# Experts' first layer: weights read from the quarter's buffer at a register's address instead of from copies

### Which function is being tuned?

```python
def _moe_ref(x, modality_id, w_gate, modality_bias, w1, w2):
    ...
    e_idx = np.argmax(logits, axis=1)
    ...
    for e in range(E):                      # E = 8
        mask = e_idx == e
        ...
        h = np.maximum(x[mask] @ w1[e], 0.0)          # 384 -> 1024
        out[mask] = gate_w[mask, None] * (h @ w2[e])  # 1024 -> 384
```

### What was edited?

The copies, their two ways of being made and their semaphores are gone. The first layer's products take their weights from `wbuf` at `e * (4 * PC) + at`, where `e` is in a register of TensorE and `at` takes 12 values (each high weight block is read for two products). The slot's expert is loaded to a register one slot ahead and kept for the second layer. TensorE itself now waits for the split of a quarter's weights, at the first slot of a quarter.

```diff
-        LAST_BY_DVE = [13, 13, 13, 16]
...
-        def copy_of_w1(n):
-
-            if n % 3 < 2:
-                return w1s[:, n % 3, :]
-            return wbuf[:, n // NSLOT % 2, NP * PC:(NP + 1) * PC].bitcast(fp16)
...
-            sp.wait_ge(eid_ok, 1)
-            for n in range(NQ * NSLOT):
-                if not copied_by_dve(n):
-                    copy_w1(n)
...
-            copy_w1(0)
-            copy_w1(1)
             columns(0)
             columns(1)
             for qq in range(NQ):
@@
-                    if n + 2 < NQ * NSLOT and copied_by_dve(n + 2):
-                        copy_w1(n + 2)
...
-            def hidden(qq, s):
+            def hidden(qq, s, e):
 
                 n = qq * NSLOT + s
                 if qq == 0:
                     pe.wait_ge(st_ok, s + 1)
-                if copied_by_dve(n):
-                    pe.wait_ge(ws_ok, copies_by_dve(n))
-                else:
-                    pe.wait_ge(ws_in[n % 3], 16 * copies_by_dma(n))
+                if s == 0:
+                    pe.wait_ge(wlow_ok, 2 * NP * (qq + 1))
                 need(pe, h_ok, n - 1)
-                w1 = copy_of_w1(n)
+                w1 = wbuf[:, qq % 2, :].bitcast(fp16)
                 for fc in range(FC):
                     for i, (kc, x, y) in enumerate([(kc, 0, y) for kc in range(KC) for y in (0, 1)] + [(kc, 1, 0) for kc in range(KC)]):
                         at = x * PC + kc * FQ + fc * P
-                        last = nc.tensor.matmul(psum[:, n % 2, fc * P:fc * P + P], w1[:, at:at + P],
+                        last = nc.tensor.matmul(psum[:, n % 2, fc * P:fc * P + P], w1[:, bass.ds(e * (4 * PC) + at, P)],
                                                 xT16[:, s, y, kc * P:kc * P + P], start=(i == 0), stop=(i == 3 * KC - 1))
                 last.then_inc(h_mm, 1)
...
-            hidden(0, 0)
+            e = expert(0)
+            hidden(0, 0, e)
             for qq in range(NQ):
                 for s in range(NSLOT):
                     if qq == 0 and s + 2 < NSLOT:
                         columns(s + 2)
-                    e = expert(s)
+                    after = expert((s + 1) % NSLOT)
                     if s + 1 < NSLOT:
-                        hidden(qq, s + 1)
+                        hidden(qq, s + 1, after)
                     elif qq < NQ - 1:
-                        hidden(qq + 1, 0)
+                        hidden(qq + 1, 0, after)
                     output(qq, s, e)
+                    e = after
```

More of the change, by code:

```diff
@@ L325, in delta_moe_kernel @@
         wss_ok = sem("wss_ok")
-        ws_ok = sem("ws_ok")
-        ws_in = [sem(f"ws_in{i}") for i in range(3)]
         wss_mm = sem("wss_mm")
@@ L741, in step @@
                                      zrow.unsqueeze(1).to_broadcast([P, z - a, DM])).then_inc(zero_in, 16)
[L743 to L750, removed]
             run_attention("SP", step)
@@ L1328, in hidden_low @@
                                                ALU.max, ALU.subtract).then_inc(h_ok, 1)
[L1330 to L1337, removed]
             def add(n):
```

### Where does the old version spend its time?

The page is one execution under the profiler, slowest core; times in us unless marked ns, Lnnn a source line. Parts: engine busy times, 40 slices in busy tenths (PEclk is TensorE's granted clock), DMA queues, the critical chain, the costliest instruction groups (busy, mean ns, idle before and its releaser), DMA issues.

```text
span 970.2 us, 27405 instructions
## 1 busy us (share of the span) xinstructions
PE 861.1 (89%) x9700; PEld 626.3 (65%) x9700; DVE 640.0 (66%) x1592; ACT 479.8 (49%) x1064; POOL 266.5 (27%) x652
## 2 busy tenths in 40 slices
PE   3348999899898993699999999999999999999998
PEld 2237888888887883587877767767454545454544
DVE  5857888879888877789879889768524242424232
ACT  3254676676676664478367376346423232323212
POOL 2445567878888734000000000010110101010000
PEclk9558999999999997799999999999999999999999
DMA  9889898877665521785276384785110101010000
GB/s 190 249 150 291 182 217 178 186 153 145 126 124 104 116 63 57 246 296 194 93 227 234 111 264 172 190 284 222 50 55 11 57 9 57 8 57 8 24 9 33
DMA packets 260269, 132.01 MB, mean 136 GB/s; under 512 B 183056, under 2 KB 248080, under 8 KB 259632
## 3 DMA queue, kind: packets, MB, share of 16 engines
q1 hardware_dynamic: 181264, 73.12, 28.9%
q10 hardware_dynamic: 75808, 47.79, 17.6%
q0 software_dynamic: 3072, 9.44, 3.2%
HBM read 74.35 MB, written 31.59 MB: 109 GB/s over the span
## 4 chain that ended last, share of the span: by engine, by line
PE 47%; DVE 17%; DMA 10%; issue 8%; POOL 8%; SPq 3%; DVEq 3%; ACT 3%; ACTq 0%; POOLq 0%
PE psum L1770 22%; PE psum L1789 7%; PE psum L1705 4%; PE psum L1718 4%; DVE arena L1256 3%; DMA inverses<-arena 3%; DVE arena L1337 2%; DMA arena<-arena 2%; DVE arena L1186 2%; DVE arena L1349 2%; DMA arena<-inverses 2%; POOL arena L573 2%; POOL arena L576 2%; PE psum L1509 1%; DVE arena L1327 1%
## 5 line engine op out<-in xcount | busy, mean ns | idle before, releaser
L1770 PE MATMUL psum<-arena 128*128 128x512 f16 x972 | 212.4, 379 | 0.4 <-DVE arena L1400 0.4
L1770 PEld LDWEIGHTS psum<-arena 128*128 128x128 f16 x972 | 95.1, 98 | 112.4 <-DVE arena L1400 0.8
L1705 PE MATMUL psum<-arena 128*128 128x128 f16 x2232 | 146.8, 220 | 12.1 <-DVE arena L1337 3.8
L1705 PEld LDWEIGHTS psum<-arena 128*128 128x128 f16 x2232 | 133.1, 99 | 32.4 <-issue 10.7
L841 POOL DMA_INDIRECT arena<-y_sorted,arena x24 | 22.8, 949 | 458.0 <-DMA y_sorted<-arena 253.1
L1718 PE MATMUL psum<-arena 128*128 x744 | 141.8, 327 | 3.4 <-DVE arena L1327 3.0
L1448 DVE SCALAR_TENSOR_TENSOR arena<-psum,arena 128x512 f32<-128x512 f32 x36 | 27.0, 751 | 141.7 <-PE psum L1770 141.7
L1718 PEld LDWEIGHTS psum<-arena 128*128 128x128 f16 x744 | 68.5, 98 | 36.7 <-issue 5.8
L1045 ACT ACTIVATE arena<-psum 128x256 f16<-128x256 f32 x124 | 47.3, 381 | 89.8 <-PE psum L1705 87.8
L1256 DVE SCALAR_TENSOR_TENSOR arena<-arena 128x384 f16<-128x384 f32 x128 | 74.8, 625 | 5.6 <-ACT arena L865 3.5
L916 ACT ACTIVATE arena<-psum 128x256 f16<-128x256 f32 x144 | 52.5, 382 | 44.0 <-PE psum L1536 43.5
(11 more groups left out here) (251 smaller groups left out, 1686.5 us busy)
## 6 DMA issues: line engine op xcount, KB each, us to landing
arena<-arena SPq DMA_DIRECT2D x62, 384.0 KB, 3.4
arena<-in_moe_w_dram ACTq DMA_DIRECT2D x57, 384.0 KB, 3.9
arena<-inverses SPq DMA_DIRECT2D x24, 512.0 KB, 5.4
keys_of<-arena SPq DMA_DIRECT2D x48, 128.0 KB, 3.5
arena<-in_moe_w_dram SPq DMA_DIRECT2D x16, 384.0 KB, 6.4
y_sorted<-arena ACTq DMA_DIRECT2D x31, 192.0 KB, 4.0
x_sorted<-arena SPq DMA_DIRECT2D x7, 768.0 KB, 7.8
arena<-in_k_dram SPq DMA_DIRECT2D x24, 192.0 KB, 4.7
```

Of the source, the lines that this page charges most:

```text
L1705: last = nc.tensor.matmul(psum[:, n % 2, fc * P:fc * P + P], w1[:, at:at + P], xT16[:, s, y, kc * P:kc * P + P], start=(i == 0), stop=(i = ...
L1770: last = nc.tensor.matmul(psum[:, 2 + 3 * (f % 2) + m, :], up_weight(w, m, kc, f), x16[:, par, kc, x, :], start=(i == 0), stop=(i == len(t ...
```

### How fast was the old version?

| | |
|---|---|
| median of 3 runs | 971.11 us |
| profiled execution, own time | 971.98 us |
| its span, mean granted TensorE clock | 970.2 us, 0.956 |
| busy over the span | PE 861.1, PEld 626.3, DVE 640.0, ACT 479.8, POOL 266.5 us |
| first-layer products L1705, first and last start | 397.2 and 677.2 us |
| second-layer products L1718, first and last start | 401.7 and 679.5 us |
| 550 to 600 us: busy | PE 47.63, PEld 36.89, DVE 42.82, ACT 34.01 us, granted clock 1.00 |

### What was predicted before the run?

The prediction took TensorE's sequencer to bound the changed kernel: register operations 0.55 us and dearer pairs 0.7 us raise issue from 1.65 to 2.9 us a slot, adding about 85 us over 124 slots; 1055 us, range 983 to 1085.

### What happened to the run time?

The kernel now needs 7.9% more time.

The changed kernel takes 1048.05 us (median of 4 runs, 1047.08 to 1049.47) against 971.67 us (967.76 to 973.03): 1.0791 times the time of before, 95% interval 1.0762 to 1.0821.

A forecast was written before the change was run, and what follows sets the result against it.

The forecast's parts named there:

- The bound before the change: Loop before the change: TensorE nearly sets the pace at 1.98 us a slot, with 1.65 us of issue hidden under it.
- the prediction's estimate of its issue: TensorE's sequencer before: 0.6 us second layer, 0.5 register load, 18 x 0.03 for first-layer pairs, 1.65 us a slot.
- The direction and size: Whole kernel: slower, chance 0.87; issue sets the pace at 2.9 us a slot, 1055 us in all.
- the register load: TensorE's sequencer, once a slot: loading the expert to a register costs 0.31 + 0.15 us, say 0.5 with its assertion.
- the surcharge: First layer: 18 pairs of weight load and product cost 0.04 us more each with a register's address, 0.7 us a slot.
- a stretch with four operations for six products: Second layer before the change: four 46 ns register operations, six products; it gave about 0.07 us a pair against 0.03 fixed.
- the register operations alone dear: First layer: the register operations cost time but register weight loads do not; about 980 us, no chance of its own given.
- the forecast 85 us: Loop: 124 slots at 2.9 to 3.0 us instead of 2.26 us add about 85 us.
- The gain on the other side: Ending the 124 copies can hardly gain over 12 us: idle time ahead of first-layer products is 12.1 us, 3.8 for DVE's copy.

### Why the kernel became slower, and what of the prediction held

**The main cause.** The 12 register operations a slot that make the addresses of the first layer's weights fill TensorE's sequencer. Each takes a place of 124 ns; with 12 of them, four for the second layer, a wait and a register load, a slot's instructions take 2.86 us to issue, while the products need 1.98 us. With the same register-addressed products, but one address for all 18 instead of twelve, the kernel took 955.21 us instead of 1048.05: 92.8 us hang on the eleven operations. With nine addresses it took 1003.72 us. Reading twelve different blocks isn't what costs: with twelve addresses fixed in the program it took 954.86 us.

**The bound before the change: right.** The forecast was that TensorE sets about 1.98 us a slot, with issue hidden beneath. The kernels without copies and with one or no register operation in the first layer run at a median of 1.98 us in the last three quarters of the loop. So the sequencer had slack before, but only some 0.3 us of it: the prediction's estimate of its issue was 1.65 us a slot, and in the trace of before the shortest distance from one register load to the next is 1.71 us.

**The direction and size: right, the price in the wrong place.** The prediction priced the 12 operations at their own 46 ns and added 0.04 us to every product with a register address: 1.8 us for a first layer, 2.9 us or more a slot. Measured were 1.58 and 2.86 us. The sum held because its errors cancelled: the first layer was priced 0.2 us too high and the second 0.1 (0.6 instead of 0.52 us), the register load too low (0.5 instead of 0.66 us), and the wait instruction of 0.11 us was left out. And the surcharge belongs to the operation and not to the product. With 2232 weight loads still addressed by register and only 124 operations the loop kept its 1.98 us. The forecast came out near by luck: it drew the surcharge from a stretch with four operations for six products, the same ratio as twelve for eighteen, so that a price for each product and one for each operation came to nearly the same. By its price 18 loads and one operation would have cost 18 x 0.07 + 0.05 + 0.6 + 0.5 = 2.4 us a slot. The case it set aside, "the register operations alone dear", at about 980 us, was the right mechanism with too small a price: 46 ns is what the row prints, 124 ns is what the sequencer loses.

Of the forecast 85 us, 76.4 came. The loop itself grew by 80.2 us (from 280.0 to 360.2, 2.90 us a slot where the sum had 2.9 to 3.0), and in the profiled runs it began 5.3 us earlier (391.9 instead of 397.2 us), for which the sum had no term.

**The weight loads are not slow.** The rate of products bears on this: with fixed addresses they start 56 ns apart in the kernel before (560.400, 560.456, 560.512 us). The Trainium skill, "TensorE: Matmul & The Clock Gate", section "Wait — 56ns, not 53.3ns?", gives 55 to 56 ns at 128 columns, and the trace agrees. The same page of the Trainium skill, section "Step-by-step: what each phase is for", says that products and weight loads can be decoded in hardware without the sequencer's own processor. In this trace pairs of products with 64 columns start 0.03 us apart, and register-addressed ones pass at the same rate as fixed ones when no register operation stands between them, which fits that; that the operation is what leaves this path is a reading that no run here proves.

**The gain on the other side: too small a bound.** The prediction said that the copies' removal could hardly give more than 12 us, the idle time ahead of the first-layer products. Without copies and with fixed addresses the kernel took 954.86 us against 972.26: 17.4 us. A product's row lasts 220 to 326 ns, so a delay that ends within it shows as no idle time of PE. The idle time ahead of the first layer's weight loads shows it better: it fell by 17.8 us, from 32.4 to 14.6. By the starts of the products, the 83 steps from a second layer's last product straight to the next first layer took 14.2 us in total instead of 26.2. The 122 steps from a first layer to the second, where no copy is waited for, took 14.4 us instead of 12.7. By quarters of the loop, from the start times in the traces, the gain was 1.7, 3.3, 3.0 and 6.0 us, and 2.8 us ahead of it. How much is VectorE's load and how much the DMA copies' latency was not tried apart.

**The sum.** Register addressing added 93.2 us (954.86 to 1048.05), removing the copies took 17.4 us away, which leaves 75.8; measured were 76.4 (971.67 to 1048.05). The forecast had 85 us.

**A term that nobody had.** Copies kept and products at register addresses took 1063.80 us, 15.75 above the changed kernel, although nothing in the loop waited for the copies. The loop had 90 more wait instructions on TensorE's sequencer, at 106 ns 9.5 us of the 10.5 us by which it was longer, and in its first quarter, where their number was the same, it took the same time (93.2 and 93.0 us). While the sequencer paces the loop, a wait that is met at once is not free. The rest is a later start of the loop (398.6 instead of 391.9 us in the profiled runs) and is not explained further.

**Rival readings that the profile excludes.** The granted clock was 1.00 in every stretch looked at between 402 and 740 us of the changed kernel, its mean 0.966 against 0.956, so the clock has no part in it. DMA was lighter (48.74 MB against 73.12 on the first queue), and VectorE and ScalarE waited longer for the products (ScalarE 167.1 us against 83.7). They followed the products and did not hold them up.

### What carries over to other kernels?

Count what an unrolled loop asks of each engine's sequencer, as one counts bytes: each different run-time address is a register operation, and each wait is an instruction, here 124 and 106 ns of TensorE's sequencer, about two products' worth each (56 ns). An address that many products share costs once, so put run-time addresses on few, large operands, and keep copies to fixed places where the operand is read in many small pieces. In a profile, look for idle weight loads put down to "issue", and for q lines whose starts leave no room.

### What did the runs show of the hardware?

- On TensorE's sequencer a register operation printed as 46 ns holds the next one off for 124 ns (median of the 1364 distances within the first layers of the changed kernel, their mean 132; the median was 124 between the second layer's operations before as well). A wait printed as 51 ns takes 106 ns when it is met at once (median of the 133 that a register operation follows in the loop of the changed kernel). What follows an expert's register load, printed as 0.31, 0.15 and 0.02 us, comes 0.66 us after its start.
- Whether the 124 ns is time that the operation occupies, or a latency until an instruction can use the register that it wrote, isn't settled, as all operations stood right ahead of their use. Two findings speak for the first. In the second layer a weight load with a fixed address stands between the operation and the product that uses its register, and it starts 49 ns behind the operation's end just as a weight load that needs the register (medians over all slots of the changed kernel). And a wait, without any such use, also takes about 55 ns beyond its own time. Operations set well ahead of their use weren't tried.
